# The first batch's q loaded ahead of k, and the first attention round in another order on three engines

## What was changed

The first batch's q is issued ahead of its k. VectorE takes the first q's maximum ahead of the first k's, and `q_max(1)` moves from the start of round 0 to behind round 0's sum and inverse of q. POOL normalizes the first q before it shifts the second. ScalarE's `exp_q(1)` moves behind `exp_k(1, 0)` in round 0, both halves together. All instructions and their sizes stay as they were.

```diff
+            load_q(0)
             load_k(0)
-            load_q(0)
             load_v(0)
             load_q(1)
             load_k(1)
...
             q_shift(0)
-            q_shift(1)
             for b in range(B):
                 q_norm(b)
+                if b == 0:
+                    q_shift(1)
                 if b + 2 < B:
                     q_shift(b + 2)
...
             for i in range(-2, B + 1):
-                if 0 <= i + 1 < B:
+                if 0 <= i + 1 < B and i:
                     exp_q(i + 1, 1)
...
                 if 0 <= i + 1 < B:
                     exp_k(i + 1, 0)
+                if i == 0:
+                    exp_q(1, 0)
+                    exp_q(1, 1)
...
                     keep_lT(i)
                 if 0 <= i + 1 < B:
                     exp_k(i + 1, 1)
-                if i + 2 < B:
+                if i + 2 < B and i != -1:
                     exp_q(i + 2, 0)
...
+            q_max(0)
             k_max(0)
-            q_max(0)
             k_neg(0)
             k_shift(0, 0)
             for i in range(B + 1):
-                if i + 1 < B:
+                if 0 < i and i + 1 < B:
                     q_max(i + 1)
...
                 if i < B:
                     q_sum_eps(i)
+                if i == 0:
+                    q_sum_inverse(0)
+                    q_max(1)
                 if i + 1 < B:
                     k_max(i + 1)
-                if i < B:
+                if 0 < i < B:
                     q_sum_inverse(i)
```

## The computation

```python
q_s = np.exp(q - q.max(-1, keepdims=True)); q_s /= q_s.sum(-1, keepdims=True) + 1e-09
k_s = np.exp(k - k.max(2, keepdims=True));  k_s /= k_s.sum(2, keepdims=True) + 1e-09
kv  = np.einsum('bhsd,bhse->bhde', k_s, v)          # q, k, v: 8 x 8 x 576 x 64, fp32
attn = np.einsum('bhsd,bhde->bhse', q_s, kv)
x = attn.transpose(0, 2, 1, 3).reshape(4608, 512)   # tokens
x = soft_moe(x, phi, w1, w2)                        # 8 experts, 4 slots each
out = routed_moe(x, w_gate, w_output_gate, v1, v2)  # 8 experts, one for each token
```

## Where the time went without the edit

| | us |
|---|---|
| median of three executions (lowest to highest) | 490.98 (487.49 to 492.27) |
| the profiled execution | 488.96 |
| its span | 487.2 |
| TensorE matmul busy in the span | 418.2 (86%) |
| VectorE busy | 289.5 (59%) |
| ScalarE busy | 231.5 (48%) |
| POOL busy | 183.1 (38%) |
| chain that ended last: TensorE 71%, VectorE 10%, issue 6%, DMA 5% | |

### Profiler output for the unedited kernel

How to read it: one execution, slowest core, us unless ns; L and a number is a source line. 1 busy time by engine, 2 the same in 40 slices (tenths; PEclk the granted TensorE clock), 3 DMA queues, 4 the chain that set the end, 5 groups by cost and what they waited for, 6 DMA issues and landing times.

```text
span 487.2 us, 11902 instructions
## 1 busy us (share of the span) xinstructions
PE 418.2 (86%) x4492; PEld 246.8 (51%) x4492; DVE 289.5 (59%) x543; ACT 231.5 (48%) x360; POOL 183.1 (38%) x129
## 2 busy tenths in 40 slices
PE   0488899999778978888668999999999999999991
PEld 0466777776545656524233555555554544444440
DVE  5887989996123000498747486677667675555520
ACT  1456677885432232166771665756657522222200
POOL 1664665554203010000222354464455444444220
PEclk9999999999967989599897999999999999999996
DMA  8979797799949999999983311661611111111110
GB/s 292 389 265 395 263 374 245 278 381 395 376 169 321 399 397 399 409 412 401 390 301 88 136 47 46 197 242 52 234 47 48 44 49 48 48 48 46 45 44 22
DMA packets 45031, 106.98 MB, mean 220 GB/s; under 512 B 4720, under 2 KB 5808, under 8 KB 44976
## 3 DMA queue, kind: packets, MB, share of 16 engines
q1 hardware_dynamic: 38048, 95.43, 52.7%
q0 software_dynamic: 4816, 10.06, 6.1%
q10 hardware_dynamic: 2112, 0.71, 0.6%
HBM read 96.25 MB, written 11.88 MB: 222 GB/s over the span
## 4 chain that ended last, share of the span: by engine, by line
PE 71%; DVE 10%; issue 6%; DMA 5%; ACT 3%; POOL 3%; SPq 0%; POOLq 0%; DVEq 0%
PE banks L1793 39%; PE banks L1430 5%; DMA big<-in_q 5%; PE banks L1597 4%; PE banks L1619 3%; PE banks L1783 3%; PE banks L1507 2%; PE banks L1671 2%; PE banks L1464 2%; PE banks L1687 2%; POOL big L555 2%; PE banks L1479 2%; DVE ring L1336 1%; PE banks L1526 1%; DVE big L930 1%
## 5 line engine op out<-in xcount | busy, mean ns | idle before, releaser
L1793 PE MATMUL banks<-big,work 128*128 (+1 forms) x864 | 196.3, 381 | 4.8 <-DVE ring L1336 3.4
L1793 PEld LDWEIGHTS banks<-big,work 128*128 128x128 f16 x864 | 83.5, 98 | 98.2 <-issue 9.8
L887 ACT ACTIVATE work<-banks 128x512 f16<-128x512 f32 x86 | 46.2, 597 | 97.2 <-PE banks L1783 97.0
L598 POOL DMA_INDIRECT out<-ring,token_of x43 | 43.5, 1013 | 111.5 <-DVE ring L1313 69.3
L590 POOL DMA_INDIRECT tok<-token_rows,token_of x43 | 63.7, 1481 | 41.4 <-DVE token_of L1280 16.3
L1336 DVE TENSOR_SCALAR ring<-banks,tok,unscale 128x512 f32<-128x512 f32 x43 | 34.8, 810 | 72.3 <-PE banks L1793 56.8
L1323 DVE SCALAR_TENSOR_TENSOR work<-banks,work 128x512 f16<-128x512 f32 x86 | 55.0, 680 | 0.0
L1430 PE MATMUL banks<-big 64*64 64x128 f32 x1152 | 39.7, 286 | 10.0 <-ACT big L621 6.0
L555 POOL TENSOR_TENSOR big<-big 128x1152 f32<-128x1152 f32 x16 | 33.6, 2118 | 29.3 <-DVE big L949 29.3
L1430 PEld LDWEIGHTS banks<-big 64*64 64x64 f32 x1152 | 35.0, 142 | 14.5 <-issue 7.3
L548 POOL TENSOR_TENSOR big<-big 128x2304 f32<-128x2304 f32 x8 | 32.4, 4052 | 26.4 <-DVE big L930 26.4
(11 more groups left out here) (237 smaller groups left out, 574.2 us busy)
## 6 DMA issues: line engine op xcount, KB each, us to landing
big<-in_moe_w SPq DMA_DIRECT2D x28, 1024.0 KB, 16.8
big<-in_moe_w SPq DMA_DIRECT2D x9, 2048.0 KB, 13.8
big<-in_k SPq DMA_DIRECT2D x8, 1152.0 KB, 6.1
big<-in_q SPq DMA_DIRECT2D x8, 1152.0 KB, 12.2
big<-in_v SPq DMA_DIRECT2D x8, 1152.0 KB, 9.6
ring<-in_moe_w SPq DMA_DIRECT2D x4, 2048.0 KB, 16.4
ring<-in_moe_w SPq DMA_DIRECT2D x8, 1024.0 KB, 11.6
kvg<-in_moe_w SPq DMA_DIRECT2D x1, 2048.0 KB, 9.3
```

The lines of the kernel that those rows point to most:

```text
L598: pool.indirect_dma_start(out=out, out_offset=bass.IndirectOffsetOnAxis(ap=token_of[:, t:t + 1].bitcast(U32), axis=0), in_=y_out[n], in_of ...
L887: act.activation(h_hi[m][:, b * 512:(b + 1) * 512], psum[2 * n + b], ACT.Relu).then_inc(h_hi_ready, 1)
L1793: last = pe.matmul(psum[4 + n], h[m][:, j * P:(j + 1) * P], w_pair[:, ds(slot, 1), w, j, :].rearrange("p o n -> p (o n)"), start=j == 0 an ...
```

## A guess before measuring

The prediction took the rounds as a chain through VectorE, POOL, ScalarE and TensorE, with no engine filled; 0.5 us gained, 2.5 lost and 1.5 regained left VectorE half a microsecond late, forecast as no change: 491.3 us, range 487.5 to 495.0.

## Measured

The edit cost 2.5% of the run time.

The changed kernel is slower: 501.43 us median of six runs (499.85 to 502.93) beside 490.27 us for the kernel before (now also of six; 490.98 was that of the first three), a ratio of 1.0246 with a 95% interval of 1.0212 to 1.0281. The forecast was 491.3 us. The span of the profiled execution went from 487.2 to 498.3 us, 11.1 us longer. Rounds are counted from 0, as in the code: round 1 works on the second q and k, round 3 on the fourth.

A forecast was written before the change was run, and what follows sets the result against it.

The forecast's parts named there:

- VectorE does the same work: First rounds: VectorE's work unchanged by the new order, so TensorE's next step begins within half a microsecond of before.
- With q first, its exponential ends near 15.4 and the first product with v starts near 17.7: First round: q's exponential, which ended at 18.85, ends near 15.4; the product starts 2.2 us earlier than 19.96.
- The second k's maximum starts at 23.6 where it started at 22.95: VectorE: the second q's maximum, 2.55 us, now stands right ahead of the second k's, estimated to start at 23.6.
- The forecast's sum: VectorE over the first rounds: 0.5 us gained, 2.5 lost, 1.5 regained, leaving it half a microsecond late.
- The next round pays 2.5 us for the late exponential: Second q's exponential ends near 36.0 behind k's, so VectorE's sum and POOL's normalizing of that q start 2.5 us later.
- The credit: Round after: the fourth q's load lands earlier, so VectorE's 1.47 us wait for it until 44.79 disappears.
- The slower way that I named: Second round's 2.5 us delay stays in full and TensorE's clock falls in longer pauses: near 496 us; 0.07 slower by over 1%.
- The end moves by about as much as the rounds are late: Third q's normalizing is 0.5 to 1.0 us late; through TensorE and the weights queued behind attention, the end moves about as much.

## Looking back

### Why the prediction was wrong

**Main cause.** VectorE's elementwise maxima of k, which read two SBUF inputs, and POOL's tensor_tensor instructions on q held one another up. In the kernel before they do not overlap by more than 0.04 us: the eight first maxima take 1210 to 1225 ns. The new order put three of VectorE's maxima, one in round 0 and two in round 1, beside POOL, and they took 4.45, 3.03 and 4.42 us in place of 1.21, 1.21 and 0.69. That is 8.8 us, and VectorE's next step behind them, k's subtraction of round 1, is 8.86 us late, of 11.1 us in the whole span. With one of POOL's instructions added to the kernel before, in an idle stretch and on data that nothing reads, the second maximum took 4.42 in place of 0.69 us and the kernel 495.04 in place of 488.38 us. With the whole change kept and only k's maximum of round 1 moved to where POOL is idle, the hold of round 0 left in place, the kernel took 493.95 us beside 489.69 for the kernel before, where the whole change took 501.43 beside 490.27.

The Trainium skill has this in SBUF — State Buffer, section "Who interferes with whom": a VectorE instruction with two SBUF inputs contends with a GpSimd (here POOL) instruction that reads SBUF, and one of the two fully blocks. The traces agree in both directions: POOL's 4.05 us became 5.03 and 5.12 where VectorE had come first.

**The second cause.** The other 3 us come from the exponential of the second q, which the change put behind k's of round 1. VectorE idled 2.86 us for it, which took the delay from 8.86 to 11.80 us. This is read from the traces; no run took the late exponential out by itself.

**The step that failed: "VectorE does the same work".** From it the forecast had TensorE's step after the second k's maximum begin within half a microsecond of its old time. The work is the same, but I took the length of each of k's maxima from a trace in which POOL was idle beside it. I considered semaphores and program order and not what POOL would be executing at the new times. The numbers stood in my own reading: I put the end of the first q's exponential at 15.4 us, so POOL's shift before it had to run from about 9 to 13, just over the first maximum of k. The term for this hold was nothing in the sum, and it measured 8.8 us.

**With q first, its exponential ends near 15.4 and the first product with v starts near 17.7.** The first half held: 15.56 (13.34 + 2.22). The product started at 21.13 because k's maximum was held 3.24 us; 17.7 and 3.24 make 20.9.

**The second k's maximum starts at 23.6 where it started at 22.95.** It started at 26.56, by the same stall, and then took until 34.96 (34.54 + 0.42) with two more. The forecast's sum counts 0.5 us as gained here; its own working, 23.6 beside 22.95, makes it a loss of 0.65.

**The next round pays 2.5 us for the late exponential, and 1.5 us come back where VectorE had waited for the fourth q.** The cost was right: VectorE idled 2.86 us. The credit failed. The fourth q's load did not land earlier; it was issued at 45.33 us in place of 28.53, and VectorE did not wait for it only because it came there 9.2 us later itself. And the delay reached TensorE by a way on which that load does not lie: POOL's normalizing of the second q was 11.71 us late (51.37) and TensorE's transposes of it 11.49 (53.64). With k's maximum of round 1 moved ahead and the exponential left late, VectorE still idled 2.02 us for it, with the granted clock at 1.00 from 24 to 44 us. That this kernel and the one with q alone put first, which has no late exponential, took nearly the same (1.0086 and 1.0101 times the kernel before) does not make the exponential free: by the traces the second had a delay of its own instead, TensorE's granted clock at 0.62 from 32 to 36 us.

**The slower way that I named, the 2.5 us delay kept in full and a falling granted clock, at 496 us.** Both happened; what it lacked were the 8.8 us of stalls ahead of them. In the changed kernel TensorE idled 7.42 us behind the stalls and then ran at a granted clock of 0.59 and 0.56 from 32 to 40 us (1.00 before), mostly at 1.2 of 2.4 GHz; four transposes took 1.12 us where they had taken 0.66. Between k's subtraction of round 1 and the load behind the last round the delay grew from 8.86 to 11.69 us.

**The end moves by about as much as the rounds are late.** That held: 11.69 us late at the end of attention, 11.1 us in the span.

### What to carry to other kernels

Before moving an instruction, lay both engines of a pair that can exclude each other on one time axis: a VectorE instruction with two SBUF inputs costs its own length plus what is left of the POOL tensor_tensor beside it (4.45 us in place of 1.21), or holds POOL where it came first (5.03 in place of 4.05). Such a stall is no idle time and stands under no wait in the profile; it is a longer instruction, and the minimum, median and maximum of one line show it at once (1210/1213/4449). Where both have to run, let a reduction (2.50 us beside POOL), or an operation with one input in PSUM (1.34), stand beside POOL, as this kernel's rounds do. And follow each delay along its own path: time that comes back on one engine does not come back on a path that leaves it before.

### What was not expected of the hardware

- The exclusion goes both ways within one hand-over. VectorE's maximum of 26.56 waited for the POOL instruction under way since 26.40, and the next POOL instruction waited for the maximum (5.03 us for 4.05). A reduction with one SBUF input (2.50 us) and a subtraction with one input in PSUM were not held; the second, beside POOL's 41.29 to 45.34 in the changed kernel, took its usual time:

```profile
41.13 1.34 DVE L928 TENSOR_TENSOR big<-big,banks 128x1152 f32<-128x1152 f32 x1
41.29 4.05 POOL L548 TENSOR_TENSOR big<-big 128x2304 f32<-128x2304 f32 x1 [7.79 <-DVE big L934]
```

- A reduction of 2304 elements over a stride of 64 elements took 4.02 to 4.22 us, one over adjacent elements 2.55.
- A stall's delay can grow behind it. In the kernel before with the added POOL instruction, one maximum was held 3.73 us; k's subtraction of round 1 was 2.90 us late (31.43) and the fifth k's load 5.32 (59.22). TensorE had idled 2.96 us in front of its next transposes, and its granted clock was 0.57 from 32 to 36 us. How much of the growth is the clock's is not shown, and the time itself (0.43 to 2.12% longer) does not tell 3.7 us from 6.2.
